# Attention feeding two expert networks: other order of the first loads and of the first products

**Trace summary.** The page is one execution under the profiler, slowest core; times in us unless marked ns, Lnnn a source line. Parts: engine busy times, 40 slices in busy tenths (PEclk is TensorE's granted clock), DMA queues, the critical chain, the costliest instruction groups (busy, mean ns, idle before and its releaser), DMA issues. The chain is left out here.

```text
span 2028.1 us, 29832 instructions
## 1 busy us (share of the span) xinstructions
PE 2000.2 (99%) x10621; PEld 1809.1 (89%) x10621; DVE 1418.1 (70%) x2462; ACT 899.6 (44%) x1664; POOL 1161.7 (57%) x1520
## 2 busy tenths in 40 slices
PE   8989999999999999999999999999999999999999
PEld 6879999999999999999999998999999999988998
DVE  5767876666667676666666778776666666778876
ACT  5763343333334333333333577433333333477775
POOL 3447655555555575555555567575555555657663
PEclk9989999999999999999999999999999999999999
DMA  7622212222212122222222212222122222212221
GB/s 137 132 66 84 63 63 74 73 63 65 82 63 63 63 76 71 64 69 77 63 63 74 73 63 63 94 76 71 63 70 76 63 63 74 72 64 63 94 73 52
DMA packets 159299, 147.69 MB, mean 73 GB/s; under 512 B 64432, under 2 KB 126128, under 8 KB 159152
## 3 DMA queue, kind: packets, MB, share of 16 engines
q1 hardware_dynamic: 159152, 145.79, 24.9%
HBM read 141.05 MB, written 4.72 MB: 72 GB/s over the span
## 5 line engine op out<-in xcount | busy, mean ns | idle before, releaser
L536 POOL TENSOR_TENSOR w_lo<-w_raw,w_hi 128x256 fp32r<-128x256 f32 x480 | 354.4, 770 | 719.0 <-ACT w_hi L915 719.0
L770 PE MATMUL psum<-w_hi,h_hi 128*128 128x512 f32 x1440 | 562.0, 390 | 0.6 <-issue 0.6
L772 PE MATMUL psum<-w_hi,h_lo 128*128 128x512 f32 x1440 | 561.8, 390 | 0.0
L771 PE MATMUL psum<-w_lo,h_hi 128*128 128x512 f32 x1440 | 560.3, 389 | 0.0
L1193 DVE SCALAR_TENSOR_TENSOR acc<-psum,prob_eps,acc 128x512 f32<-128x512 f32 x516 | 386.5, 750 | 228.4 <-PE psum L772 218.1
L711 PE MATMUL psum<-x_hi_a,w_hi 128*128 128x384 f32 x1296 | 435.0, 336 | 3.9 <-DVE c L1160 3.1
L714 PE MATMUL psum<-x_hi_a,w_lo 128*128 128x384 f32 x1296 | 434.8, 336 | 0.0
L713 PE MATMUL psum<-x_lo_a,w_hi 128*128 128x384 f32 x1296 | 433.9, 335 | 0.0
L529 POOL TENSOR_TENSOR w_lo<-s_tmp,w_hi 128x256 fp32r<-128x256 f32 x480 | 346.7, 752 | 6.1 <-ACT w_hi L910 6.1
L772 PEld LDWEIGHTS psum<-w_hi,h_lo 128*128 128x128 f32 x1440 | 270.3, 188 | 56.3
L770 PEld LDWEIGHTS psum<-w_hi,h_hi 128*128 128x128 f32 x1440 | 270.3, 188 | 49.8 <-issue 0.9
(11 more groups left out here) (122 smaller groups left out, 2791.0 us busy)
## 6 DMA issues: line engine op xcount, KB each, us to landing
w_raw<-in_moe_w_dram SPq DMA_DIRECT2D x192, 512.0 KB, 3.6
w_raw<-in_moe_w_in_dram SPq DMA_DIRECT2D x24, 512.0 KB, 3.4
w_raw<-in_moe_w_out_dram SPq DMA_DIRECT2D x24, 512.0 KB, 3.7
v_l<-in_v_dram SPq DMA_DIRECT2D x24, 128.0 KB, 2.8
out_dram<-acc SPq DMA_DIRECT2D x2, 1536.0 KB, 6.1
raw_l_q<-in_q_dram SPq DMA_DIRECT2D x8, 288.0 KB, 5.1
raw_l_k<-in_k_dram SPq DMA_DIRECT2D x8, 288.0 KB, 6.2
raw_s_q<-in_q_dram SPq DMA_DIRECT2D x16, 144.0 KB
```

What stands on the lines that cost most here:

```text
L536: pool.tensor_tensor(w2_lo[n % 2][piece], w2_raw[piece], w2_hi[n % 2][piece].bitcast(f32), ALU.subtract).then_inc(w2_lo_s, 1)
L770: pe.matmul(dst, h_hi[:, i, kk, js], w2_hi[s][:, i, :], start=(i == 0), stop=False)
L771: pe.matmul(dst, h_hi[:, i, kk, js], w2_lo[s][:, i, :], start=False, stop=False)
L772: mm = pe.matmul(dst, h_lo[:, i, kk, js], w2_hi[s][:, i, :], start=False, stop=(i == 1))
```

**Old kernel.**

| | before |
|---|---|
| median of 3 runs | 2031.73 us (2028.39 to 2032.45) |
| the profiled execution | 2029.9 us, span 2028.1 us |
| TensorE matmul busy | 2000.2 us (99%) |
| VectorE busy | 1418.1 us (70%) |
| ScalarE busy | 899.6 us (44%) |
| POOL busy | 1161.7 us (57%) |
| moved by DMA | 147.69 MB, mean 73 GB/s |

**Reference program.**

```python
def attention(q, k, v):                      # 4 batches, 8 heads, 576 tokens, 64 wide
    scores = np.matmul(q, k.transpose(0, 1, 3, 2)) / np.sqrt(D)
    rel = pos[:, None] - pos[None, :]
    mask_local = (rel >= 0) & (rel < 32)                              # heads 0 to 3
    mask_strided = (rel >= 0) & (pos[None, :] % 32 == pos[:, None] % 32)   # heads 4 to 7
    scores = np.where(masks, scores, -1e9)
    attn = np.exp(scores - scores.max(-1, keepdims=True))
    return np.matmul(attn / (attn.sum(-1, keepdims=True) + 1e-9), v)

def moe(x, w_gate, w1, w2):                  # 2304 tokens x 512, 8 experts, 1024 hidden
    logits = x @ w_gate
    P = np.exp(logits - logits.max())
    for _ in range(8):
        P /= P.sum(1, keepdims=True) + 1e-9
        P /= P.sum(0, keepdims=True) + 1e-9
        P *= N / E
    return sum(P[:, e:e + 1] * (np.maximum(x @ w1[e], 0) @ w2[e]) for e in range(E))

def moe2(x, w_in, w_out):                    # 2048 hidden, ELU between
    return elu(x @ w_in) @ w_out

x = attention(q, k, v) -> (2304, 512);  out = moe2(moe(x))
```

**Modification.** Loads of local v go from SyncE to POOL: those of the first batch right behind its memsets, those of the next batches one a step. In the first batch ScalarE issues the first half of k and the masks. Only four of the eight local fills (the first halves of q and k) stand before the first scores; the others come in steps 0 and 1, and the strided fills of batch 0 two steps later. Before the first fill TensorE makes 17 products of a tile of ones into a bank that nobody reads. At the other end the first unit's P1, P6, P5, P2 and P7 stand one a step from the last score step on, ahead of that step's context, in the two banks of the fills and in bank X; the splits of x and of the weights are put into other steps to match, and the first split of the second unit's weights comes earlier. The diff, cut to its core (replacements of `bank(..)[:, 0:HTOK]` by `up_ps(n, ..)` in VectorE's and ScalarE's functions are left out):

```diff
...
+    FILLS_0 = FILLS // 2
+    WARM = 17
...
+        def up_ps(n, acc_bank):
+            if n == 0:
+                acc_bank = {W: FILL, X: X, Z: FILL + 1}[acc_bank]
+            return bank(acc_bank)[:, 0:HTOK]
...
-        qk_in = [[sem(f"{n}_in_{kind}") for n in "qk"] for kind in "ls"]
+        l_in = [[sem(f"{n}_in_l{half}") for half in range(2)] for n in "qk"]
+        s_in = [sem(f"{n}_in_s") for n in "qk"]
...
+        def load_local(eng, b, n, f):
+            tokens = (q, k)[n].rearrange("b h (f p j) d -> f p j b h d", f=2, j=L_RUN // 2)
+            eng.dma_start(raw_l[n][:, f * (L_RUN // 2):(f + 1) * (L_RUN // 2), :]
+                          .rearrange("p j (h d) -> p j h d", h=NH),
+                          tokens[f, :, :, b, 0:NH, :]).then_inc(l_in[n][f], 16)
...
+        def fill_part(kind, f):
+            if kind == 0:
+                return (f // 2) % 2, f % 2, f // 4
+            return f // 4, (f // 2) % 2, f % 2
+        def by_vector(b, kind, f):
+            return b == 0 and kind == 0 and f % 2 == 1
         def fills_at(b, g):
-            if g < FILLS // 2:
-                return [(b, 1, 2 * g), (b, 1, 2 * g + 1)]
+            if b == 0 and g < (FILLS - FILLS_0) // 2:
+                return [(0, 0, FILLS_0 + 2 * g), (0, 0, FILLS_0 + 2 * g + 1)]
+            i = g if b else g - (FILLS - FILLS_0) // 2
+            if i < FILLS // 2:
+                return [(b, 1, 2 * i), (b, 1, 2 * i + 1)]
...
         X0_T = {(2, 5): (1,), (2, 7): (2,), (2, 8): (3,), (3, 0): (4,)}
-        X0_HI = {(2, 5): 0, (2, 9): 1, (3, 0): 2, (3, 2): 3, (3, 4): 4, (3, 6): 5, (3, 8): 6}
-        X0_LO = {(2, 6): 0, (2, 10): 1, (3, 1): 2, (3, 3): 3, (3, 5): 4, (3, 7): 5, (3, 9): 6}
-        W0_S = {(3, 2): 0, (3, 4): 1, (3, 6): 2, (3, 8): 3}
-        W0_LO_S = {(3, 10): (0, 1), (3, GROUPS): (2, 3)}
-        W0_HI_A, W0_HI_S, W0_LO_A = (3, 3), (3, 9), (3, 8)
+        X0_HI = {(2, 5): 0, (2, 9): 1, (2, 10): 2, (3, 1): 3, (3, 3): 4, (3, 5): 5, (3, 7): 6}
+        X0_LO = {(2, 6): 0, (2, 10): 1, (3, 0): 2, (3, 2): 3, (3, 4): 4, (3, GROUPS + 2): 5, (3, GROUPS + 3): 6}
+        W0_S = {(3, 1): 0, (3, 2): 1, (3, 3): 2, (3, 4): 3}
+        W0_LO_S = {(3, 7): (0, 1), (3, 8): (2, 3)}
+        W0_HI_A, W0_HI_S, W0_LO_A = (3, 4), (3, 6), (3, 6)
+        P1_AT, P6_AT, P5_AT, P2_AT, P7_AT = [(B - 1, GROUPS + i) for i in range(-1, 4)]
+        SNAP_AT, U2_AT, W1_HI_A = (B - 1, GROUPS), (B - 1, GROUPS + 1), (B - 1, GROUPS + 2)
...
-            def load_qk_local(b):
+            def load_qk_local(b, parts):
                 wait(sp, filled, (b - 1) * (2 * FILLS) + FILLS if b else 0)
-                for n, src in enumerate((q, k)):
-                    tokens = src.rearrange("b h (f p j) d -> f p j b h d", f=2, j=L_RUN // 2)
-                    for f in range(2):
-                        sp.dma_start(raw_l[n][:, f * (L_RUN // 2):(f + 1) * (L_RUN // 2), :]
-                                     .rearrange("p j (h d) -> p j h d", h=NH),
-                                     tokens[f, :, :, b, 0:NH, :]).then_inc(qk_in[0][n], 16)
+                for n, f in parts:
+                    load_local(sp, b, n, f)
...
                     sp.dma_start(raw_s[n][:, :, h * D:(h + 1) * D],
-                                 tokens[:, :, b, NH + h, :]).then_inc(qk_in[1][n], 16)
-            def load_v_local(b):
-                view = v.rearrange("b h s d -> s b h d")
-                for t in range(L_TILES):
-                    wait(sp, ctxed, (b - 1) * GROUPS + t + 1 if b else 0)
-                    s0 = max(0, t * L_ROWS - STRIDE)
-                    sp.dma_start(v_l[:, t, :, 0:D], view[s0:s0 + P, b, 0:NH, :]).then_inc(v_in[t], 16)
+                                 tokens[:, :, b, NH + h, :]).then_inc(s_in[n], 16)
...
             sp.dma_start(ident[:, :], eye.ap()).then_inc(ident_in, 16)
-            load_qk_local(0)
-            sp.dma_start(masks[:, :, :], hidden.ap()).then_inc(masks_in, 16)
+            load_qk_local(0, [(0, 0), (0, 1), (1, 1)])
...
             load_qk_strided(0, 1)
-            load_v_local(0)
...
                 if b + 1 < B:
-                    load_qk_local(b + 1)
+                    load_qk_local(b + 1, [(0, 0), (1, 0), (0, 1), (1, 1)])
...
                 load_v_strided(b, 4)
-                if b + 1 < B:
-                    load_v_local(b + 1)
...
         def _(pool):
+            def load_v_local(b, t):
+                view = v.rearrange("b h s d -> s b h d")
+                wait(pool, ctxed, (b - 1) * GROUPS + t + 1 if b else 0)
+                s0 = max(0, t * L_ROWS - STRIDE)
+                pool.dma_start(v_l[:, t, :, 0:D], view[s0:s0 + P, b, 0:NH, :]).then_inc(v_in[t], 16)
+            pool.memset(ones[:, :], 1.0).then_inc(ones_made, 1)
...
                 pool.memset(m[:, :, :, D:D + 1], 1.0).then_inc(pads_made, 1)
-            pool.memset(ones[:, :], 1.0).then_inc(ones_made, 1)
...
+            for t in range(L_TILES):
+                load_v_local(0, t)
...
+                if 4 <= g < 4 + L_TILES and b + 1 < B:
+                    load_v_local(b + 1, g - 4)
...
         def fill_copies(kind, f):
-            which, pair, half = f // 4, (f // 2) % 2, f % 2
+            which, pair, half = fill_part(kind, f)
...
             def fill(b, kind, f):
-                which, pair, half = f // 4, (f // 2) % 2, f % 2
-                if f % (FILLS // 2) == 0:
-                    pe.wait_ge(qk_in[kind][which], (2, NH)[kind] * 16 * (b + 1))
+                which, pair, half = fill_part(kind, f)
+                if kind == 0 and pair == 0:
+                    pe.wait_ge(l_in[which][half], 16 * (b + 1))
+                if kind == 1 and f % (FILLS // 2) == 0:
+                    pe.wait_ge(s_in[which], NH * 16 * (b + 1))
...
                 kind = int(g >= L_TILES)
-                if g == 0 or g == L_TILES:
-                    fill_read(pe, b * (2 * FILLS) + FILLS * (kind + 1) - 2)
-                    fill_read(pe, b * (2 * FILLS) + FILLS * (kind + 1) - 1)
+                need = {0: FILLS if b else FILLS_0, L_TILES // 2: FILLS, L_TILES: 2 * FILLS}
+                if g in need:
+                    fill_read(pe, b * (2 * FILLS) + need[g] - 2)
+                    fill_read(pe, b * (2 * FILLS) + need[g] - 1)
...
                 xh, xl = x_op(n, i)
-                d = bank(dst)[:, 0:HTOK]
+                d = up_ps(n, dst)
...
+            pe.wait_ge(ones_made, 1)
+            for _ in range(WARM):
+                pe.matmul(bank(AUX)[:, 0:P], ones[:, :], ones[:, :], start=True, stop=True)
...
             pe.wait_ge(pads_made, 4)
-            for f in range(FILLS):
+            for f in range(FILLS_0):
...
                     transpose_exps(*e)
+                if (b, g) == P1_AT:
+                    p1(0)
+                if (b, g) == P6_AT:
+                    pe.wait_ge(masked, GROUP_ALL - 1)
+                    p6(0)
+                if (b, g) == P5_AT:
+                    p5(0)
+                if (b, g) == P2_AT:
+                    p2(0)
+                if (b, g) == P7_AT:
+                    p7(0)
...
                     logit_round(LOGIT_AT[b, g])
-                if (b, g) == (B - 1, GROUPS):
-                    pe.wait_ge(masked, GROUP_ALL)
-                    p1(0)
-                if (b, g) == (B - 1, GROUPS + 1):
-                    p6(0)
-                if (b, g) == (B - 1, GROUPS + 2):
-                    pe.wait_ge(prob_out, GROUP_ALL)
-                    p5(0)
-            p2(0)
-            p7(0)
...
+            load_local(act, 0, 1, 0)
+            act.dma_start(masks[:, :, :], hidden.ap()).then_inc(masks_in, 16)
...
             act.activation(top_neg[:, :], ones[:, 0:1], ACT.Exp)
-            for f in range(0, FILLS, 2):
+            for f in range(0, FILLS_0, 2):
...
                 for f in fills_at(b, g):
-                    fill_copy(*f)
+                    if not by_vector(*f):
+                        fill_copy(*f)
...
                     split_w1_s(0)
+                if (b, g) == SNAP_AT:
+                    snap(0)
+                if (b, g) == W1_HI_A:
+                    split_w1_a(1)
...
                     elu_r(u, E12, c12[u % 2][:, :])
-                if n < U:
+                if 0 < n < U:
...
                     elu_e(u, E12)
-                if n + 1 < U:
+                if 0 < n and n + 1 < U:
...
-            for f in range(1, FILLS, 2):
+            def fill_copy_v(f):
...
+            for f in range(1, FILLS_0, 2):
+                fill_copy_v(f)
...
                     row_max(b, g)
+                for f in fills_at(b, g):
+                    if by_vector(*f):
+                        fill_copy_v(f[2])
...
                     split_w1_a(0)
+                if (b, g) == U2_AT:
+                    make_u2(0)
...
                         relu_lo(u, H12, c12[u % 2][:, :])
-                if more:
+                if 0 < n < U:
...
```

(20 more changed lines are left out.)

**Predicted.** TensorE was taken to bound nearly the whole program. Terms of 4 + 1.5 + 3 + 4 = 12.5 us, less about 1 for collisions, gave 11.5 us off 2031.73: 2020 us, range 2012 to 2028.

**Effect.** Change in run time: -0.30%.

| | before | after |
|---|---|---|
| median | 2031.51 us (2028.39 to 2034.94, 12 runs) | 2025.0 us (2023.07 to 2027.35, 12 runs) |
| ratio, 95% interval | | 0.9970 [0.9962, 0.9977] |
| span of the profiled execution | 2028.1 us | 2023.1 us |

The change makes the kernel 6.5 us (0.3%) faster. Totals hardly move; this is the head of the page of after.

What follows compares the result with a forecast made beforehand.

Steps and rivals of the forecast that it cites:

- The premise: Whole program: TensorE never rests after the attention stage, so time won before about 155 us reaches the end whole.
- the term for the last steps (4 us): Attention's end: first products between transposes and contexts fill TensorE's waits and may hold the clock, 4 us.
- the two for the start (4 and 1.5 us): Batch 0: first scores at about 10.5 us instead of 14.27, 4 us; quicker pace from idle products, 1 to 2 us.
- the one for SyncE's queue (3 us): Middle: without the loads of local v SyncE's queue runs ahead, 3 us, the rest going to POOL's issues.
- the 1.5 us lost to the clock from 140 to 144 us: Last steps: TensorE did 2.97 us of work there at 1.2 GHz, about 1.5 us lost.
- the 2.5 us behind them: Last steps: some 2.5 us more lost in the slow stretch behind 140 to 144 us.
- The 1 us set aside for new collisions: Whole change: about 1 us taken off the summed gain for new collisions.
- the part feared most: Batches 0 to 2: POOL's issues delay shifts about 1 us in 18 steps, giving 2038 us; slower by over 0.2%: 0.05.

Runs made afterwards that it cites:

- the tail's part alone: Kernel before with only the tail's new split steps and the first unit's products one a step from the last score step: 2025.33 us, ratio 0.9970.
- the start's part alone: Kernel before with only ScalarE's early issues, idle products and four local fills before the first scores, local v still on SyncE: 2031.94 us, ratio 1.0006.

**Why the prediction was right, and where it was not.**

The forecast was 2020 us, faster, in a range of 2012 to 2028; measured were 2025.0 us, 6.5 us faster where 11.5 were forecast. The direction and the range held. The premise held too: after the attention stage the time is fixed, 1863.3 to 1864.5 us from the first product with w2 to the end in every profiled execution. Of the sum, the term for the last steps (4 us) was about right in size and had the wrong reason, the two for the start (4 and 1.5 us) were worth nothing, and the one for SyncE's queue (3 us) about 1. That the sum of them still lay in a range 16 us wide is in part luck: the change moved the splits only to match the new places of the products, and they brought what the forecast expected of the products.

**The main cause.** The gain is that the splits of x and of the first weights leave the steps of the last strided tiles. With nothing changed in the kernel before but the five tables that say in which step each split is made, it took 2024.75 us against 2030.94, a ratio of 0.9968 [0.9956, 0.9981]; the whole change has 0.9970 [0.9962, 0.9977]. Before, VectorE was busy 3.90 of the 4 us from 136 to 140 us while TensorE was busy 2.51; its splits stood ahead of the masks, and behind a mask stand POOL's shift, ScalarE's exponentials and then TensorE's transposes. The mask of the last scores started 3.7 us behind them before, and 0.8 us with the new tables. From the last scores to the first product with w2 it took 28.5 us before, 22.8 after, and 23.5 with the tables alone. Which of the tables brings how much is open.

**The last steps: first products put between the transposes and the contexts were to fill TensorE's waits and might hold the clock, 4 us.** The size was near (the tail's part alone: 2025.33 us against 2030.38, ratio 0.9970). The reason was wrong. With the products back in their old places in the changed kernel the time was 2024.2 us, no worse, and the clock stayed at 1.00. With the products moved and the splits left where they were, it was 2032.75 us, ratio 1.0012: the second product then waited 2.43 us for POOL's splits. The fall of the granted clock to 0.50 behind 140 us came after the waits that the late masks made: with the tables alone TensorE was busy 3.67 of the 4 us from 136 to 140, and the clock stayed at 1.00. The trace of before had it. The forecast read TensorE's idle time and low clock from 140 to 144 us and not who was full in the 4 us ahead of that. Of its estimate, the 1.5 us lost to the clock from 140 to 144 us come out of the rows; the 2.5 us behind them do not: at a mean granted clock of 0.65 from 144 to 148 us and 1.00 from then on it is about 1.4 us.

**The start: first scores 4 us earlier, and 1 to 2 us more from the quick pace.** The first scores did come 3.4 us earlier and ran at the quick pace (1.07 us for four instead of 1.99). The step that failed is that a lead at the first scores would last. With the start's part alone the kernel took 2031.94 us against 2030.38 (ratio 1.0006 [0.9998, 1.0015]), and batch 1 began at 42.2 us, as before (42.3). In four kernels the trace shows TensorE run into the next wait, and the granted clock fall to 0.50 in it or behind it:

- In the changed kernel TensorE waits 2.9 us for strided q, and the granted clock is 0.50 to 0.52 from 18 to 24 us. POOL's loads of local v are in transfer beside that of strided q: with them issued by SyncE behind strided q and k instead, this wait was gone and the first strided scores came at 26.6 us, not 31.2.
- There the next wait followed, of 1.55 us, for ScalarE's copies of strided k: the strided fills, now two steps later, end right before the scores that need them. The clock was 0.50 from 27 to 33 us, the step took 5.0 us instead of 2.6, and the kernel 2023.9 us, with the same ratio as the whole change (0.9969 and 0.9970). With the start's part alone the same wait and fall made a step of 4.2 us. Copies shared out to VectorE cut this wait only to 1.1 us, and the time was 2025.2 us.
- With local v behind strided q, the copies shared out and the split of the third piece of x in its old steps, batch 1 did begin 2.3 us ahead of before; a wait of 1.7 us for strided v came next, the clock fell again, and batch 3 began 1.2 us behind before.

The fall does not come in every execution: with the same start code the clock once held through the wait for strided q, and batch 1 began at 40.4 us. The idle products quicken an engine that then waits: without them the time was 2023.15 us, no worse.

**The middle: without the loads of local v SyncE's queue was to run ahead, 3 us.** The waits of 4.0 us for strided v did go. POOL's issues alone gave 2029.39 us, ratio 0.9992 [0.9983, 1.0001], about 1 us and not clear of nothing; they also made the first strided scores of batch 0 1.3 us later. In the whole change batch 3's first steps gave up 1.9 us more, by a collision the forecast did not name: VectorE's split of the third of the seven pieces of x now falls beside a 128x768 difference on POOL and takes 3.05 us instead of 1.27. With that split back in its old steps the kernel took 2022.34 us, ratio 0.9956 [0.9943, 0.9968], and these steps 18.2 us instead of 20.1. The 1 us set aside for new collisions was too little, and the part feared most, POOL's issues delaying the shifts, did not become a loss.

A better version follows: the old start, local v of batches 1 to 3 on POOL, the tail's part, and the split of the third piece of x in its old steps took 2020.5 us, ratio 0.9947 [0.9933, 0.9961].

**What to carry to other kernels.**

Where the bottleneck engine idles in a stage, look first at which other engine is full there or just before, and which of its instructions stand ahead of the one that is waited for; moving side work off that stage was worth 6 us here, moving TensorE's own work nothing. That an engine is full is not enough: in the fastest version VectorE was busy 9.59 of the 10 us from 110 to 120, and TensorE 9.61. A lead at the first instruction counts only as far as the next data or copy that everything waits for, and the wait can cost more than its length when the granted clock falls in it, so follow the timeline to the next stage before putting it into a sum. And when work moves to another step, check what runs beside it on the engine it can collide with.

**What the runs showed of the hardware.**

- VectorE's split of 128x768 has two inputs in SBUF. In the changed kernel POOL (GpSimd) ran its shift to 110.60 us and a 128x768 difference to 112.38; the split started at 110.14, took 3.05 us and ended at 113.19, 0.81 us behind POOL. With the split in its old step POOL's shift ran to 110.45; the split took 1.27 us and ended at 111.25, 0.80 us behind the shift, and it was POOL's next instruction, started at 110.40, that took 1.44 us where its like took 0.72. The Trainium skill, "SBUF — State Buffer", section "SBUF: two separate sides", says that a VectorE instruction with two SBUF inputs and a GpSimd instruction that reads SBUF lock one pair of ports for a whole instruction, and the other blocks. The trace agrees, and the row of the one that is blocked, VectorE's or POOL's, holds the blocked time as busy time. Why POOL's second instruction came first in one case and VectorE's in the other is not shown.
- Four score products took 1.99 us at the start, without idle products, and 1.07 with them, while the granted clock of both stretches reads 1.00. The Trainium skill, "TensorE: Matmul & The Clock Gate", section "What's actually happening", says that slow is the default and activity releases it; the products' durations agree with that, the clock column at the start of the span does not show it. With the same idle products and the start's part alone the four took 1.66 us, at a granted clock of 0.90 from 8 to 12 us.
- The same start code ran with the clock held at 1.00 from 16 to 24 us in one profiled execution (batch 1 at 40.4 us) and fallen to 0.60 from 16 to 20 us and 0.50 from 20 to 24 in another (45.3 us). Both waited 2.3 to 2.4 us for strided q before it. So one trace of such a start is no measure of it.
- The same four issues of strided q took SyncE 3.63 us in the kernel before, 5.39 us with nothing changed but POOL's six loads of local v in transfer beside them, 5.03 us with the changed start alone, and 7.40 us with both.
- The 24 loads of local v took 1152 packets from POOL's queue. Without them and without the two loads that ScalarE issues (1312 packets) SyncE's queue has 13984 fewer packets, so the loads of local v took 12672 there. In total there are 11519 fewer packets for the same 147.7 MB.
